# Gate weights as three bf16 parts, turns and expert products taken in parts, and an early flag for the second block's expert

**Profiler page.** The page is one execution under the profiler, slowest core; times in us unless marked ns, Lnnn a source line. Parts: engine busy times, 40 slices in busy tenths (PEclk is TensorE's granted clock), DMA queues, the critical chain, the costliest instruction groups (busy, mean ns, idle before and its releaser), DMA issues.

```text
span 580.4 us, 10095 instructions
## 1 busy us (share of the span) xinstructions
PE 545.0 (94%) x3244; PEld 437.9 (75%) x3245; DVE 321.3 (55%) x526; ACT 290.7 (50%) x478; POOL 129.3 (22%) x191
## 2 busy tenths in 40 slices
PE   3877999999999999999999999989999999999984
PEld 3366786888877788878888888867888888888763
DVE  4578866666676645655456666575544221247520
ACT  5478556677676645644444565236344222246410
POOL 4584232223222221200000000012332121232120
PEclk9899999999999979999999999999999999999997
DMA  9779962533352332323424820219726211127110
GB/s 236 113 179 258 262 146 69 137 105 105 87 160 86 89 83 61 86 82 101 145 73 173 309 63 0 73 26 357 307 67 259 77 54 36 36 73 276 54 31 12
DMA packets 88748, 71.80 MB, mean 124 GB/s; under 512 B 34439, under 2 KB 71303, under 8 KB 88712
## 3 DMA queue, kind: packets, MB, share of 16 engines
q1 hardware_dynamic: 85112, 63.21, 37.2%
q0 software_dynamic: 2560, 7.61, 3.7%
q10 hardware_dynamic: 1040, 0.52, 0.3%
HBM read 64.63 MB, written 7.08 MB: 124 GB/s over the span
## 4 chain that ended last, share of the span: by engine, by line
PE 81%; DVE 7%; ACT 4%; issue 4%; DMA 2%; SPq 1%; DVEq 0%; POOL 0%; ACTq 0%; POOLq 0%
PE ps L1206 68%; PE ps L1200 5%; PE ps L1399 2%; PE ps L1284 2%; PE ps L1264 1%; PE ps L1273 1%; DMA qst<-in_q_dram 1%; SPq L315 1%; DVE w1s L1150 1%; PE ps L1240 1%; DVE gf L935 1%; DMA vwin<-vsum 1%; DVE sc L853 1%; ACT g_hi L671 1%; DVE kT L825 1%
## 5 line engine op out<-in xcount | busy, mean ns | idle before, releaser
L1206 PE MATMUL ps<-wo_hi,g_hi 128*128 128x512 f32 x192 | 78.4, 408 | 0.0
L1206 PE MATMUL ps<-xhi,wi_hi 128*128 128x512 f32 x192 | 77.1, 402 | 1.1 <-DVE xlo L843 1.1
L1206 PE MATMUL ps<-w1s,xs_hi 128*128 (+1 forms) x240 | 75.6, 396 | 1.0 <-DVE xs_lo L1043 1.0
L1206 PE MATMUL ps<-xhi,wi_lo 128*128 128x512 f32 x192 | 75.9, 395 | 0.0
L1206 PE MATMUL ps<-xlo,wi_hi 128*128 128x512 f32 x192 | 75.7, 394 | 0.0
L1206 PE MATMUL ps<-wo_hi,g_lo 128*128 128x512 f32 x192 | 75.2, 392 | 0.0
L1206 PE MATMUL ps<-wo_lo,g_hi 128*128 128x512 f32 x192 | 74.8, 390 | 0.0
L887 DVE TENSOR_TENSOR wo_lo<-wo,wo_hi 128x512 fp32r<-128x512 f32 x48 | 42.9, 893 | 24.8 <-ACT wo_hi L624 23.6
L935 DVE TENSOR_TENSOR gf<-ps,sig 128x512 f32<-128x512 f32 x48 | 33.2, 691 | 37.7 <-ACT sig L663 37.6
L1206 PE MATMUL ps<-w_hi,hT_hi 128*128 (+1 forms) x120 | 49.5, 413 | 3.9 <-DVE hT_lo L1048 3.2
L937 DVE TENSOR_TENSOR g_lo<-gf,g_hi 128x512 fp32r<-128x512 f32 x48 | 33.6, 699 | 33.4 <-ACT g_hi L671 33.4
(11 more groups left out here) (197 smaller groups left out, 991.1 us busy)
## 6 DMA issues: line engine op xcount, KB each, us to landing
wi<-in_moe_w_in_dram SPq DMA_DIRECT2D x48, 256.0 KB, 3.2
wo<-in_moe_w_out_dram SPq DMA_DIRECT2D x48, 256.0 KB, 2.7
over_xhi<-in_moe_w_dram SPq DMA_DIRECT2D x10, 1024.0 KB, 7.0
over_xlo<-in_moe_w_dram SPq DMA_DIRECT2D x20, 512.0 KB, 6.8
vwin<-in_v_dram SPq DMA_DIRECT2D x20, 192.0 KB, 3.9
qst<-in_q_dram SPq DMA_DIRECT2D x12, 256.0 KB, 5.1
vst<-in_v_dram SPq DMA_DIRECT2D x6, 512.0 KB, 7.8
x_rows<-x SPq DMA_DIRECT2D x12, 256.0 KB, 3.3
```

The lines of the kernel that those rows point to most:

```text
L1206: last = pe.matmul(dst, lhs[x], rhs[y], start=start and i == 0, stop=stop and i == 2)
```

**Starting point.**

| | us |
|---|---|
| Time, median of 3 runs (lowest, highest) | 585.34 (584.55, 587.72) |
| The profiled execution's own time | 582.26 |
| Its span in the trace | 580.4 |
| TensorE busy, of the span | 545.0 (94%) |
| VectorE busy | 321.3 (55%) |
| ScalarE busy | 290.7 (50%) |
| GpSimd busy | 129.3 (22%) |
| TensorE busy of 7.0 us, 376.0 to 383.0 | 4.42 |
| TensorE busy of 14.7 us, 391.8 to 406.5 (16 DMA engines 98% busy) | 13.32 |
| TensorE busy of 149.0 us, 419.0 to 568.0 | 145.93 |

**Task.**

```python
logits = x @ w_gate                       # 1536 x 8
expert_idx = argmax(logits, axis=1)
probs = exp(logits - logits.max(-1)); probs /= probs.sum(-1) + 1e-9
gate_w = probs[arange(N), expert_idx]
for e in range(8):
    mask = expert_idx == e
    h = maximum(x[mask] @ w1[e], 0.0)     # 512 -> 1024
    out[mask] = gate_w[mask, None] * (h @ w2[e])   # 1024 -> 512
```

**Change tried.** The gate weights are no longer gathered by an f32 product of copies of `bm` and `am`; each weight is cut into three bf16 parts that take the places of `am`'s three columns, the same bf16 `bm` serves, and the three sums are added by a reduction. This product now stands behind the second block's hidden layer. Block 0's hidden rows are turned and copied in two halves, and all output products take their high parts first (`out_high`), with a wait for the low part only before `out_low`. The hidden products do the same and begin when the high part of the rows is there. A flag `second_i` tells TensorE whether the second block belongs to the second expert, before the full plan is ready. ScalarE takes the exponential first and makes one column of `am`; VectorE builds `am` before `bm`, makes the gate weights before the slot lists, and block 0's low part behind them. The first gathers take their indices straight from the table.

```diff
@@ gpsimd @@
-                pool.tensor_copy(gix[:, :], gather_ix[:, bass.ds(b, 1)]).then_inc(gix_ok, 1)
-                after(pool, gix_ok, b + 1)
+                if isinstance(b, int):
+                    index = gather_ix[:, b:b + 1]
+                else:
+                    index = gix[:, 0:1]
+                    pool.tensor_copy(index, gather_ix[:, bass.ds(b, 1)]).then_inc(gix_ok, 1)
+                    pool.wait_ge(gix_ok, b - 3)
@@ scalar @@
+            act.wait_ge(shifted_ok, 1)
+            act.activation(expl[:, :, :], shifted[:, :, :], ACT.Exp).then_inc(expl_ok, 1)
             relu(0, 0)
             relu(0, 1)
-            hidden_part(0)
-            act.wait_ge(shifted_ok, 1)
-            act.activation(expl[:, :, :], shifted[:, :, :], ACT.Exp).then_inc(expl_ok, 1)
-
-            act.wait_ge(onehots_ok, 1)
-            act.copy(bmf, bm[:, :, :].rearrange("p (a c) s -> p a c s", a=KD)).then_inc(bmf_ok, 1)
+            act.wait_ge(first_ht_ps, 1)
+            act.copy(hT_hi[:, 0:KD, :], ps[:, 5, :].rearrange("p (a s) -> p a s", s=P)).then_inc(first_hh_ok, 1)
+            act.wait_ge(am_ok, 1)
+            act.activation(am[:, :, 2, :], am[:, :, 0, :], ACT.Copy, scale=row_id[:, 0:1]).then_inc(am_rows_ok, 1)
+            act.wait_ge(ht_ps, 1)
+            act.copy(hT_hi[:, KD:, :], ps[:, 6, :].rearrange("p (a s) -> p a s", s=P)).then_inc(hh_ok, 1)
@@ vector @@
+            dve.tensor_scalar(second_i[:, :], end[:, 0:1], 1.0, None, ALU.is_le).then_inc(second_known, 1)
...
-            dve.tensor_tensor(bm[:, :, :], bcast(iota128[:, :], 1, [P, NT, P]), bcast(within, 2, [P, NT, P]),
-                              ALU.is_equal)
-            TB = [P, NT, MAXB]
-            link(dve.tensor_tensor(am[:, :, 0, :], bcast(iota20[:, :], 1, TB), bcast(blkf, 2, TB), ALU.is_equal))
-            dve.tensor_tensor(am[:, :, 1, :], am[:, :, 0, :], bcast(where[:, 0, :], 2, TB), ALU.mult)
-            dve.tensor_tensor(am[:, :, 2, :], am[:, :, 0, :], bcast(where[:, 1, :], 2, TB), ALU.mult).then_inc(onehots_ok, 1)
-            hidden_part(0)
+            TB = [P, NT, MAXB]
+            dve.tensor_tensor(am[:, :, 0, :], bcast(iota20[:, :], 1, TB), bcast(blkf, 2, TB), ALU.is_equal).then_inc(am_ok, 1)
+            dve.wait_ge(am_ok, 1)
+            dve.tensor_tensor(am[:, :, 1, :], am[:, :, 0, :], bcast(where[:, 0, :], 2, TB), ALU.mult)
             dve.tensor_tensor(bm[:, :, :], bcast(iota128[:, :], 1, [P, NT, P]), bcast(within, 2, [P, NT, P]),
-                              ALU.is_equal)
+                              ALU.is_equal).then_inc(onehots_ok, 1)
+            dve.wait_ge(expl_ok, 1)
+            link(dve.tensor_reduce(den, expl[:, :, :], AX, ALU.add))
+            link(dve.tensor_scalar(den, den, 1e-9, None, ALU.add))
+            link(dve.reciprocal(gatew, den))
...
             dve.tensor_copy(gather_ix[:, 1:MAXB], slotv[:, 1, 1:]).then_inc(ix_ok, 1)
+            hidden_part(0)
...
             dve.tensor_copy(metai[:, :], meta[:, :]).then_inc(meta_ok, 1)
-            dve.wait_ge(expl_ok, 1)
-            link(dve.tensor_reduce(den, expl[:, :, :], AX, ALU.add))
-            link(dve.tensor_scalar(den, den, 1e-9, None, ALU.add))
-            link(dve.reciprocal(gatew, den))
-            dve.tensor_tensor(amg, am[:, :, 0, :], bcast(gatew, 2, TB), ALU.mult).then_inc(amg_ok, 1)
             x_part(1)
+            link(dve.tensor_copy(parts[:, 0, :], gatew))
+            link(dve.tensor_tensor(gatew, gatew, parts[:, 0, :], ALU.subtract))
+            link(dve.tensor_copy(parts[:, 1, :], gatew))
+            dve.tensor_tensor(am[:, :, 1, :], am[:, :, 0, :], bcast(parts[:, 1, :], 2, TB), ALU.mult)
+            link(dve.tensor_tensor(gatew, gatew, parts[:, 1, :], ALU.subtract))
+            link(dve.tensor_tensor(am[:, :, 2, :], am[:, :, 0, :], bcast(gatew, 2, TB), ALU.mult))
+            dve.tensor_tensor(am[:, :, 0, :], am[:, :, 0, :], bcast(parts[:, 0, :], 2, TB), ALU.mult).then_inc(amg_ok, 1)
@@ tensor @@
-            def hidden_half(n, slot):
+            def hidden_half(b, n, slot):
                 at = slice(n * HALF, (n + 1) * HALF)
                 for a in range(KD):
-                    last = thrice(ps[:, 2 + n, :], (xs_hi[:, a, :], xs_lo[:, a, :]),
-                                  (w1s[:, slot, 0, a, at], w1s[:, slot, 1, a, at]), a == 0, a == KD - 1)
+                    for i in range(2):
+                        pe.matmul(ps[:, 2 + n, :], xs_hi[:, a, :], w1s[:, slot, i, a, at], start=a == 0 and i == 0, stop=False)
+                if n == 0:
+                    after(pe, xsl_ok, b + 1)
+                for a in range(KD):
+                    last = pe.matmul(ps[:, 2 + n, :], xs_lo[:, a, :], w1s[:, slot, 0, a, at], start=False, stop=a == KD - 1)
                 last.then_inc(he_ps, 1)
...
+            def out_high(slot, part):
+                for a in part:
+                    for i, w in enumerate((w2_hi, w2_lo)):
+                        pe.matmul(ps[:, 0, :], hT_hi[:, a, :], w[:, slot, a, :], start=a == 0 and i == 0, stop=False)
+
+            def out_low(b, slot):
+                after(pe, hl_ok, b + 1)
+                for a in range(KF):
+                    last = pe.matmul(ps[:, 0, :], hT_lo[:, a, :], w2_hi[:, slot, a, :], start=False, stop=a == KF - 1)
+                last.then_inc(y_ps, 1)
...
-            turn_h(0)
-
+            pe.wait_ge(hs_ok, 1)
+            transposes(5, lambda a: hs[:, a * P:(a + 1) * P], KD).then_inc(first_ht_ps, 1)
+            pe.wait_ge(hs_ok, 2)
+            transposes(6, lambda a: hs[:, (KD + a) * P:(KD + a + 1) * P], KD).then_inc(ht_ps, 1)
+            pe.wait_ge(w2l_ok, KD)
+            pe.wait_ge(gtv_ok, 2)
+            pe.wait_ge(first_hh_ok, 1)
+            out_high(0, range(KD))
             pe.wait_ge(onehots_ok, 1)
+            pe.wait_ge(am_rows_ok, 1)
             for i in range(NT):
...
             last.then_inc(slot_ps, 1)
-            pe.wait_ge(w2l_ok, KD)
-            pe.wait_ge(hl_ok, 1)
-            pe.wait_ge(gtv_ok, 2)
-            expert_out(0, 0)
+            pe.wait_ge(hh_ok, 1)
+            out_high(0, range(KD, KF))
+            out_low(0, 0)
+            pe.wait_ge(second_known, 1)
+            j = pe.value_load(second_i[0:1, 0:1], min_val=0, max_val=1)
             turn_x(1)
-            pe.wait_ge(bmf_ok, 1)
+            before = pe.alloc_register("before")
+            pe.reg_mov(before, expert_hidden(1, j))
             pe.wait_ge(amg_ok, 1)
             for i in range(NT):
-                last = pe.matmul(ps[:, 7, GATES:GATES + MAXB], bmf[:, i // (NT // KD), i % (NT // KD), :], amg[:, i, :],
-                                 start=i == 0, stop=i == NT - 1)
+                last = pe.matmul(ps[:, 7, GATES:GATES + 3 * MAXB], bm[:, i, :],
+                                 am[:, i, :, :].rearrange("p a b -> p (a b)"), start=i == 0, stop=i == NT - 1)
             last.then_inc(gate_ps, 1)
```

More of the change, by code:

```diff
@@ L90, in attention_gelu_ffn_routed_experts @@
         first_i = sb("first_i", [P, 1], I32)
+        second_i = sb("second_i", [P, 1], I32)
         shifted = sb("shifted", [P, NT, E])
@@ L102, in attention_gelu_ffn_routed_experts @@
         gates = sb("gates", [P, MAXB])
+        parts = sb("parts", [P, 2, NT], BF16)
+        row_id = sb("row_id", [P, 1])
         slotf = sb("slotf", [P, MAXB])
@@ L161, in attention_gelu_ffn_routed_experts @@
         raw2 = over_xlo[:, :, 0:2 * DM].rearrange("p a (b d) -> p a b d", d=DM)
-        bmf = over_xhi[:, :, FE:FE + (NT // KD) * P].rearrange("p a (c s) -> p a c s", s=P)
-        amg = over_xlo[:, 0:1, FE:FE + NT * MAXB].rearrange("p a (i b) -> p (a i) b", b=MAXB)
         le = over_xlo[:, 3:4, FE:FE + MAXB * E].rearrange("p a (b e) -> p (a b) e", e=E)
-        sel = over_xlo[:, 0:1, FE + NT * MAXB:FE + NT * MAXB + 2 * E * E].rearrange("p a (c b e) -> p (a c) b e", b=E, e=E)
+        sel = over_xlo[:, 0:1, FE:FE + 2 * E * E].rearrange("p a (c b e) -> p (a c) b e", b=E, e=E)
         hs = sbl("hs", [P, FE])
@@ L206, in attention_gelu_ffn_routed_experts @@
             "shifted_ok", "expl_ok", "ohb_ok", "rank_ps", "onehots_ok", "slot_ps", "meta_ok", "ix_ok", "rt"))
-        gtv_ok, first_ohb, first_rank, first_known, bm0_ok, slot0_ps, ix0_ok, bmf_ok, amg_ok, gate_ps = map(sem, (
-            "gtv_ok", "first_ohb", "first_rank", "first_known", "bm0_ok", "slot0_ps", "ix0_ok", "bmf_ok", "amg_ok",
+        gtv_ok, first_ohb, first_rank, first_known, bm0_ok, slot0_ps, ix0_ok, amg_ok, gate_ps = map(sem, (
+            "gtv_ok", "first_ohb", "first_rank", "first_known", "bm0_ok", "slot0_ps", "ix0_ok", "amg_ok",
             "gate_ps"))
         ktv_sb = sem("ktv_sb")
+        second_known = sem("second_known")
+        first_ht_ps, first_hh_ok, am_ok, am_rows_ok = map(sem, ("first_ht_ps", "first_hh_ok", "am_ok", "am_rows_ok"))
         raw1_in, raw2_in = ([sem(f"raw{i}_in{half}") for half in range(2)] for i in (1, 2))
@@ L466, in _ @@
                       allow_small_or_imprecise_dtypes=True)
```

(50 more changed lines are left out.)

**Outcome.** The kernel needs nearly the same time, 0.49% less.

| | before | after |
|---|---|---|
| Time, median (lowest to highest) of 20 runs, us | 584.62 (581.97 to 588.28) | 582.07 (579.49 to 584.91) |
| Ratio to before | | 0.9951, 95% interval 0.9932 to 0.9970 |
| The profiled execution's own time, us | 582.26 | 583.15 |
| Its span, us | 580.4 | 581.3 |

The kernel became about 0.5% faster, 2.9 us by the ratio (1.8 to 4.0 by its interval). The two profiled executions stand the other way round (the after one is 0.9 us longer), so they must be compared stage by stage, and each difference asked whether it belongs to the change.

What follows compares the result with a forecast made beforehand. TensorE's own work was taken to bound the kernel, except around blocks 0 to 2 and before the last output product. 2.2 + 1.3 = 3.5 us, so 585.34 becomes 581.8 us, range 579.5 to 584.8.

Steps and rivals of the forecast that it cites:

- 2.2 us at blocks 0 to 2: Blocks 0 to 2: of the savings there, 2.2 us was taken as what reaches the loop.
- The end, forecast 1.3 us: Last output product: TensorE waits 2.54 us for the last low part; starting on the high part saves about 1.3 us.
- Block 0, forecast 2.3 us: Block 0: output products fill TensorE's idle 1.16 and 0.73 us; with the halved turns, 2.3 us saved.
- block 1's hidden layer forecast to end about 3 us earlier: Blocks 0 and 1: filled idle time and the cheaper gate product make block 1's hidden layer end about 3 us earlier.
- 2.3 and 2.2 less 0.8: Blocks 0 and 1: 2.3 us at block 0, 2.2 from the bf16 gate product, less 0.8 of bare split of block 1's rows.
- The saved index copy makes up for most of it: Third block's gather: plan about 1.2 us later, mostly offset by the saved index copy; rows land at about 396.6.
- Block 2's hidden layer, forecast to begin 1.6 us earlier: Block 2: its hidden layer, started at 399.65 before, starts at about 398.0, after TensorE waits for the gathered rows.
- Reordering in the loop brings nothing: Inside the loop: TensorE is saturated, so reordering high and low parts there should bring nothing.
- The strongest way to slower: Third block's gather lands several us later, TensorE returns at lower clock: about 587 us; slower by over 0.5% given 0.09.

**Why the prediction was right, and which of its terms were not.**

The forecast was 581.8 us, 3.5 us less than the 585.34 known then, in a range of 579.5 to 584.8 us; the measured median is 582.07 us against 584.62, and the ratio of 0.9951 is 2.9 us. The sum was near, but by luck in part: its two terms were wrong in opposite ways. 2.2 us at blocks 0 to 2 and 1.3 us at the end were forecast; the traces show 2.8 us at the end, and of the whole gain of 2.9 us (1.8 to 4.0) that leaves about nothing, give or take 1 us, for blocks 0 to 2 and the loop.

**The main cause of the gain is the last output product.** It now starts on the high part of the turned rows and does not wait for VectorE to make the low part. The idle time before it fell from 2.54 to 1.29 us, and its 24 matmuls took 5.90 us on the chain instead of 7.41, because TensorE's granted clock over that stretch was 1.00 instead of 0.83. Together these are 2.8 us. With only the output products' order and wait changed, the kernel took 582.47 us, a ratio of 0.9956; with everything changed but that wait, 585.47 us, a ratio of 0.9992 (each interval about 0.003 wide to either side).

**The end, forecast 1.3 us: a term mis-sized by half.** The shorter wait was right to 0.05 us. What was missed is the clock. In the trace of before, the second to the eighth matmul of that product started 0.43 us apart (granted clock 0.50, the 1.2 GHz level) and those from the tenth on 0.23 us (1.00, the 2.4 GHz level). I took that slow stretch as given, though it followed the very pause that the change shortens. In two traces with a pause of 2.54 us the product took 7.63 and 7.64 us from its first matmul to the result; in four with a pause of 1.28 or 1.29 us it took 6.12 us or less.

The Trainium skill, in "TensorE: Matmul & The Clock Gate", section "Part 1: The HAM clock gate", says that the throttled state is the default and that activity releases it. These six traces fit that at this place: the lower clock followed the longer pause both times and the shorter one never. Elsewhere the length of a pause did not settle it (the last section has the cases).

**Block 0, forecast 2.3 us: right.** From ScalarE's second relu of block 0 (378.65 us before, 382.14 after) to the end of block 0's output product TensorE took 10.0 us before and 7.8 after.

**Blocks 0 and 1 together, block 1's hidden layer forecast to end about 3 us earlier: right.** Counted from that relu it ended 3.0 us earlier (15.8 us for 18.7), although the terms that the forecast named, 2.3 and 2.2 less 0.8, add to 3.7. The gate product did fall from 2.71 to 0.52 us, but it had hidden more than 0.8 us: TensorE now waited 0.69 us for block 1's gathered rows and 0.93 us more while they were split. The gate product now stands behind the hidden layer, and when TensorE was ready for block 2's rows it was 2.4 us ahead of the kernel before (16.1 us for 18.6).

**"The saved index copy makes up for most of it": the step that failed.** The prediction saw that the plan would be ready later and that the third block's gather waits for it. It let the saved copy of the indices pay for that, and kept the landing at 396.6 us. The copy was never what held this gather. In the trace of before it ran while TensorE turned block 1's rows, and the gather was issued 0.76 us behind the end of that turn (389.09):

```profile
388.49 0.60 PE L1200 MATMUL ps<-ident,xr 128*128 128x128 f32 x4
388.74 0.18 POOL L536 COPY gix<-gather_ix 128x1 int32<-128x1 int32 x1 [3.66 <-DVE metai L1128]
389.85 0.97 POOL L540 DMA_INDIRECT xr<-x_rows,gix  x1 [0.93 <-PE ps L1200]
```

After, the turn of block 1's rows (390.59 to 391.25) was long done and the plan came last. Between the plan and the issue were 2.1 us before and, without the copy, still 2.0 us after. So, counted from the same relu, the plan came 1.1 us later (block 0's low part now goes ahead of it on VectorE) and the issue 1.0 us later. The transfer itself then took 7.4 us instead of 6.5. Why is not shown: it was issued 0.56 us behind the first weight load instead of beside it, but with only the output products changed it was issued beside it and took 8.1 us. The rows landed 1.8 us later than before, at a TensorE that was there 2.4 us sooner; before, they had lain ready for 0.8 us. That made 3.5 us of waiting, and 1.9 us more in slow matmuls behind it (the twelve transposes 2.57 instead of 1.31 us, and 2.44 instead of 1.82 for the first eight hidden matmuls). Block 2's hidden layer, forecast to begin 1.6 us earlier, began 0.9 us later by the relu's count (21.9 us for 21.0). In this pair of traces nothing was left of the gain at blocks 0 and 1. When that one gather was issued ahead of the wait for the plan, it landed in 3.2 us, TensorE did not wait, and the kernel took 579.10 us, a ratio of 0.9891.

The Trainium skill, in "DMA: Bandwidth & Descriptors", section "Queues, rings and completion order", has each DMA engine take turns between the queue rows with work, a packet at a time. That the same gather took 3.2 us when issued 1.7 us ahead of the weight loads and 6.5 to 8.1 us when issued beside or just behind them agrees with sharing of that kind; no run here shows the turns themselves.

**"Reordering in the loop brings nothing": nearly.** From the result of block 1 to that of the last block but one the loop took 149.58 us before and 149.08 after. With the output products alone reordered it took 149.65, and in three more kernels that carry the hidden products' new order 148.91 to 149.10. So half a microsecond belongs to the change and not to the output products' order. The hidden products' order is the nearest cause, but it was not tested alone.

**The strongest way to slower, a late gather and a lower clock behind it, which was to give about 587 us, took place in the trace.** It cost about what had been saved at blocks 0 and 1, so the time stayed on the side of the end's gain. No worth of the cheaper gate product can be seen in this kernel as it stands: with it issued five times over, 1.89 us instead of 0.52, the kernel took 581.14 us, a ratio of 0.9944, and TensorE still waited 2.50 us for the gather.

**What to carry to other kernels.**

When a stage ahead of a transfer is made shorter, find what releases the transfer, and ask whether that moved too. Here a gather that needed only the list of indices waited for a plan that it did not read, and issuing it ahead of that wait brought 3.0 us by the medians, where the work saved on TensorE alone had brought nothing that could be measured. A pause of TensorE costs its length and, where the clock falls, the slow matmuls behind it; when the trace shows slow matmuls after a wait, count them with the wait. Judge a change of half a per cent by stages that the clock did not touch, or by many runs: single profiled executions of these two kernels stood in the wrong order, and the stage of blocks 0 and 1 took 27.81 and 30.12 us in two traces of nearly the same code.

**What the runs showed of the hardware.**

- The clock can fall without a pause that the change makes. Behind the same 32 narrow gate-logit matmuls, the first 6.3 us of block 0's hidden layer was granted 1.00 in two of the six traces and 0.73 in four. The code up to there that the kernel before has showed both, and so did the changed kernel's. It cost 1.6 us in the changed kernel's trace. The Trainium skill, in "TensorE: Matmul & The Clock Gate", section "Part 1: The HAM clock gate", says that the number of slow matmuls at a kernel's start differs from run to run of the same kernel; these traces show a difference of that kind in the middle of one.
- Twelve narrow bf16 matmuls took 0.52 us in this view, sixty of them 1.89 us. Five times the short group would be 2.6 us. An estimate from the two is 0.029 us for each matmul and 0.18 us once for the group.
- The length of a pause alone did not say whether the clock would fall. In front of block 2's rows, TensorE idled 2.50 us with the gate product issued five times and was granted 1.00 over the 5.1 us behind it; with the output products waiting for the low part it idled 2.07 us there and was granted 0.66 over the 5.0 us behind it. Behind the same idle time of 1.16 us ahead of the slot product and 0.5 to 0.7 us behind it, block 0's output product was granted 1.00 in the kernel before and 0.67 with the output products alone reordered, in code that the two share.
- An indirect gather of 128 rows of 2 KB landed in 3.2 us when issued 1.7 us ahead of the weight loads. Issued within 0.02 us of the first load it took 6.5 and 8.1 us in two traces, and issued 0.55 to 0.56 us behind it 7.4, 7.8 and 8.0 us in three. The two placings overlap; only going well ahead of the loads stands apart.
